# One core, attention then two MLPs: loads issued further ahead, splits and sink additions moved inside a step, a block's last down product carried into the next block

### Which function is being tuned?

```python
# q, k, v: [4, 8, 768, 64] float32; n_sink = 4, window = 128
def _attn_ref(q, k, v, n_sink, window):
    scores = scale * np.matmul(q, k.transpose(0, 1, 3, 2))
    keep = (pos[None, :] < n_sink) | ((rel >= 0) & (rel < window))     # rel = query - key
    scores = np.where(keep, scores, -1e9)
    ...                                                                # softmax over keys
    return np.matmul(a, v)

def reference(...):
    x = attention output as [3072, 512]
    h = np.maximum(x @ w_in, 0.0)                                      # w_in [512, 2048]
    x = h * h @ w_out                                                  # w_out [2048, 512]
    # 8 experts, each token goes to the one with the largest logit
    e_idx = np.argmax(x @ w_gate, axis=1)
    for e in range(8):
        h = np.maximum(x[mask] @ w1[e], 0.0)                           # w1 [8, 512, 1024]
        out[mask] = gate_w[mask] * eom[mask, e] * (h @ w2[e])          # w2 [8, 1024, 512]
```

### What does the change do?

Transfers: SP issues a unit's q and k before the v of the unit two earlier instead of one earlier in the head; from block 1 on the order of the q/k and v transfers is as before, written one unit ahead, and `load_vs` comes two units later. In the head the first `split_v` comes after the first normalisation (DVE) and the first exponentials (ACT). GpSimd's constants are made after the first unit of block 0 rather than after unit 0, and the waits on them follow. Weight pieces of the dense MLP are requested at the end of a step, one piece further ahead. In each step of `block_of`, `split_qk` on ACT and DVE and the first sink addition `x_whole` on DVE come before the second `hidden` instead of after it. The last down product of block t comes in the first step of block t+1, after the transposes; `rows_out(t)`, which copies that block's sums out of PSUM on ACT, comes in that step too, after `split_qk`, before the second `hidden`.

```diff
@@ SP
-            load_v(0)
+            sp.dma_start(raw_v[:, :, :], v_in[0:1].rearrange("a p b d -> p (a b) d")).then_inc(v_raw, 16)
...
+            load_qk(2)
+            load_v(1)
+            load_qk(3)
+
             def loads_of(b, last=False):
+                ahead = 4 if isinstance(b, int) and b == 0 else 3
                 for h in range(H):
                     n = H * b + h
+                    if not (ahead == 4 and h > 4):
+                        if not (last and h + 3 >= H):
+                            load_qk(n + ahead)
+                    elif h > 5:
+                        load_qk(n + 3)
                     if not (last and h + 2 >= H):
-                        load_qk(n + 2)
-                    if not (last and h + 1 >= H):
-                        load_v(n + 1)
-                    if not last and h == 5:
+                        load_v(n + 2)
+                    if not last and h == 6:
                         load_vs(b + 1)
@@ POOL
             cut_pt(0)
-            made(pool.memset(mask0[:, :], 0.0))
...
-            pool.sem_inc(const_dve, 1)
+            def constants():
+                made(pool.memset(mask0[:, :], 0.0))
...
+                pool.sem_inc(const_dve, 1)
...
                         cut_pt(n)
+                    if not lead and i == 0:
+                        constants()
@@ PE block_of
                     if js[0] > 0:
                         mlp_down(t, js[0] - 1)
+                    elif lead:
+                        mlp_down(t - 1, NJ - 1)
...
-                mlp_down(t, NJ - 1)
+                if isinstance(t, int) and t == NB - 1:
+                    mlp_down(t, NJ - 1)
 
             head()
+            block_of(0, 0, route=False)
             pe.wait_ge(wg_in, 16)
             pe.wait_ge(const_dve, 1)
-            block_of(0, 0, route=False)
@@ ACT head
                 split_qk(0)
-                split_v(0)
                 split_qk(1)
                 exps_all(0)
+                split_v(0)
                 split_vs(0)
...
                         mlp_weights_hi(HEAD_PIECES[u])
-                        load_piece(HEAD_PIECES[u] + STAGED - 1)
+                    if u - 1 in HEAD_PIECES:
+                        load_piece(HEAD_PIECES[u - 1] + STAGED)
@@ ACT block_of
                     for k in BLOCK_PIECES.get(i, ()) if lead == 0 else ():
-                        load_piece(k + STAGED - 1)
                         mlp_weights_hi(k)
+                    if split:
+                        split_qk(n + 2)
+                    if route and i == 0:
+                        rows_out(t - 1)
                     if len(js) > 1:
                         hidden(t, js[1])
-                    if split:
-                        split_qk(n + 2)
...
                         split_v(n + 1)
-                if not (isinstance(t, int) and t == NB - 1):
-                    rows_out(t)
+                    for k in BLOCK_PIECES.get(i, ()) if lead == 0 else ():
+                        load_piece(k + STAGED)
@@ DVE block_of
                     if more:
+                        if lead == 0 and u == H - 1:
+                            dve.wait_ge(masks_ready, 3)
                         merge(m, 0, after)
...
+                    if split:
+                        split_qk(n + 2)
+                    if ends in (0, 1):
+                        x_whole(t + 1, 2 * ends, up[0])
                     if len(js) > 1:
                         hidden(t, js[1])
-                    if split:
-                        split_qk(n + 2)
                     if att and u == 2:
                         split_vs(t + 1)
-                    if ends in (0, 1):
-                        x_whole(t + 1, 2 * ends, up[0])
@@ DVE
             head()
-            dve.wait_ge(masks_ready, 3)
+            block_of(0, 0, route=False)
             dve.wait_ge(const_dve, 1)
-            block_of(0, 0, route=False)
```

More of the change, by code:

```diff
@@ L499, in _ @@
-            made(pool.tensor_copy(tokens[:, :], table[:, 1, 0:QB]))
-            pool.sem_inc(const_dve, 1)
+            def constants():
+                made(pool.memset(mask0[:, :], 0.0))
+                made(pool.affine_select(out=mask0[:, :], in_=mask0[:, :], compare_op=ALU.is_ge, fill=NEG, base=0,
+                                        pattern=[[-1, P]], channel_multiplier=1))
+                made(pool.affine_select(out=mask0[:, :], in_=mask0[:, :], compare_op=ALU.is_ge, fill=NEG, base=window - 1,
+                                        pattern=[[1, P]], channel_multiplier=-1))
+                if n_sink:
+                    made(pool.memset(mask0[:, 0:n_sink], NEG))
+                made(pool.memset(mask1[:, :], 0.0))
+                made(pool.affine_select(out=mask1[:, :], in_=mask1[:, :], compare_op=ALU.is_ge, fill=NEG, base=0,
+                                        pattern=[[-1, SINK]], channel_multiplier=1))
+                pool.sem_inc(masks_ready, 1)
+                made(pool.memset(ones_b[:, :], 1.0))
+                made(pool.affine_select(out=before_b[:, :], in_=ones_b[:, :], compare_op=ALU.is_gt, fill=0.0, base=0,
+                                        pattern=[[1, P]], channel_multiplier=-1))
+                made(pool.memset(ones8[:, :], 1.0))
+                made(pool.memset(seen[:, :], 0.0))
+                made(pool.iota(tiles_i[:, :], pattern=[[1, E]], base=0, channel_multiplier=0))
+                for q in range(QB):
+                    made(pool.tensor_copy(iota_e[:, q, :], tiles_i[:, :]))
+                made(pool.iota(table[:, 0, :], pattern=[[REGION, E]], base=0, channel_multiplier=0))
+                for q in range(QB):
+                    made(pool.tensor_copy(region0[:, q, :], table[:, 0, :]))
+                made(pool.iota(table[:, 1, 0:QB], pattern=[[P, QB]], base=0, channel_multiplier=1))
+                made(pool.tensor_copy(tokens[:, :], table[:, 1, 0:QB]))
+                pool.sem_inc(const_dve, 1)
```

### What did one profiled run look like?

The page is one execution under the profiler, slowest core; times in us unless marked ns, Lnnn a source line. Parts: engine busy times, 40 slices in busy tenths (PEclk is TensorE's granted clock), DMA queues, the critical chain, the costliest instruction groups (busy, mean ns, idle before and its releaser), DMA issues.

```text
span 1224.2 us, 18750 instructions
## 1 busy us (share of the span) xinstructions
PE 1104.7 (90%) x5816; PEld 949.3 (78%) x5817; DVE 735.5 (60%) x1828; ACT 545.1 (45%) x1207; POOL 230.1 (19%) x352
## 2 busy tenths in 40 slices
PE   3468899999998999999999999984989999899996
PEld 3357788978987988988988988973867778677875
DVE  4777787777776777777777673354373422635222
ACT  4455655455445445445445443243363322634221
POOL 3322121231231222132132130022000000000000
PEclk9999999999999999999999999996989999999998
DMA  4234422122121221212212103027373411541110
GB/s 150 86 97 131 131 76 60 57 77 60 49 85 42 68 74 51 68 51 74 64 53 76 58 23 147 1 78 240 140 234 117 163 52 34 195 146 37 35 49 20
DMA packets 40751, 105.56 MB, mean 86 GB/s; under 512 B 5662, under 2 KB 13854, under 8 KB 40672
## 3 DMA queue, kind: packets, MB, share of 16 engines
q1 hardware_dynamic: 26016, 53.95, 14.4%
q10 hardware_dynamic: 9936, 36.18, 8.8%
q0 software_dynamic: 4720, 14.46, 3.1%
HBM read 89.85 MB, written 15.76 MB: 86 GB/s over the span
## 4 chain that ended last, share of the span: by engine, by line
PE 69%; DVE 14%; ACT 7%; issue 5%; DMA 2%; POOL 2%; ACTq 1%; DVEq 0%; POOLq 0%; SPq 0%
PE triple L639 17%; PE triple L653 15%; PE triple L817 12%; PE double L840 12%; PE double L579 3%; PE triple L827 2%; PE triple L611 2%; PE double L668 1%; DVE kl L1119 1%; DVE r L1216 1%; DVE qk L1118 1%; DVE wset L1112 1%; DVE xsum L1207 1%; PE triple L806 1%; ACT wset L871 1%
## 5 line engine op out<-in xcount | busy, mean ns | idle before, releaser
L639 PE MATMUL triple<-xthi,wset 128*128 128x384 f32 x1024 | 291.2, 345 | 11.3 <-DVE xsum L1207 9.4
L653 PE MATMUL triple<-wset,h2hi 128*128 128x512 f32 x768 | 249.2, 405 | 0.5 <-DVE h2lo L1218 0.5
L639 PEld LDWEIGHTS triple<-xthi,wset 128*128 128x128 f32 x1024 | 189.8, 190 | 18.9 <-DVE xsum L1207 12.0
L840 PE MATMUL double<-wset,eht 128*128 128x512 f32 x672 | 176.6, 403 | 0.2
L817 PE MATMUL triple<-wset,ext 128*128 128x512 f32 x672 | 173.9, 409 | 1.6 <-DVE ext L1437 1.6
L639 PE MATMUL triple<-xtlo,wset 128*128 128x384 f32 x512 | 173.8, 340 | 0.0
L653 PEld LDWEIGHTS triple<-wset,h2hi 128*128 128x128 f32 x768 | 137.6, 190 | 25.5 <-DVE h2lo L1218 1.2
L817 PEld LDWEIGHTS triple<-wset,ext 128*128 128x128 f32 x672 | 128.6, 195 | 30.6 <-issue 1.9
L653 PE MATMUL triple<-wset,h2lo 128*128 128x512 f32 x384 | 152.1, 396 | 0.0
L935 ACT ACTIVATE r<-triple 128x384 f32<-128x384 f32 x128 | 62.9, 491 | 183.5 <-PE triple L639 182.9
L840 PEld LDWEIGHTS double<-wset,eht 128*128 128x128 f32 x672 | 122.5, 190 | 27.4 <-issue 3.0
(11 more groups left out here) (171 smaller groups left out, 1689.1 us busy)
## 6 DMA issues: line engine op xcount, KB each, us to landing
raw_qk<-qk SPq DMA_DIRECT2D x64, 454.0 KB, 3.3
stage<-w_exp ACTq DMA_DIRECT2D x56, 512.0 KB, 5.4
raw_v<-v SPq DMA_DIRECT2D x64, 128.0 KB, 2.7
xg<-expert_rows SPq DMA_DIRECT2D x29, 257.0 KB, 2.7
mlp_stage<-w_mlp ACTq DMA_DIRECT2D x13, 512.0 KB, 3.6
stage<-w_exp SPq DMA_DIRECT2D x8, 512.0 KB, 6.5
raw_vs<-vs SPq DMA_DIRECT2D x8, 256.0 KB, 3.3
expert_rows<-pad_row POOLq DMA_DIRECT2D x7, 257.0 KB, 5.1
```

The source lines that it names most:

```text
L639: mm = pe.matmul(up[j % 2][:, 0:BT], w_in[:, a, j // 2, c, P * (j % 2):P * (j % 2) + P], xt[par][b][:, c, :], start=c == 0 and (a, b) == P ...
L653: mm = pe.matmul(acc[q][:, :], h2[a][:, j % 2, P * q:P * q + P], w_out[:, b, j, :], start=j == 0 and (a, b) == PASSES[0], stop=j == NJ - 1 ...
L840: mm = pe.matmul(yps[:, :], eht[a][:, P * c:P * c + P], w2[par][:, b, c, :], start=c == 0 and (a, b) == PASSES[0], stop=c == FC - 1 and (a ...
```

### How fast was the old version?

| what | before |
|---|---|
| time, median of 3 runs | 1223.02 us (1221.62 to 1223.79) |
| the profiled execution's own time, its span | 1225.79 us, 1224.2 us |
| PE, DVE, ACT, POOL busy, share of the span | 90%, 60%, 45%, 19% |
| PE busy in 0 to 84 us (head) | 40.3 us |
| PE and DVE busy in 84 to 180 us (block 0) | 82.8 us, 78.6 us |
| mean of one DVE operation on a hidden piece, L1216 and L1218 | 554 ns, 644 ns |
| one ACT split of q and k, L887 | 0.95 us |
| granted TensorE clock, mean of the span | 0.977 |

### Faster or slower?

Faster: a run takes 1.6% less time than it did.

The changed kernel takes 1203.47 us, median of 4 runs (1201.88 to 1204.93), against 1223.40 us of the kernel before on the same chip (four runs; the 1223.02 us above are the median of three of them): 19.9 us less, ratio 0.9836 with a 95% interval of 0.9822 to 0.9850. The profiled execution has a span of 1202.4 us beside 1224.2 us before.

What follows compares the result with a forecast made beforehand. The prediction took TensorE to bound the blocks and the chain through all engines the head; 2.5 + 7 + 4 - 3 = 10.5 us won gave 1212.5 us, range 1203 to 1221.

Steps and rivals of the forecast that it cites:

- Head: Before block 0: moving GpSimd's constants lets its cut and the values product of unit 1 come about 2.5 us earlier.
- the early transfers of q and k: In the head: claimed to win nothing, because the wait for unit 2's transfer stays.
- TensorE's wait for the sink addition: Seventh step of a block, six joints, 9.4 us: the addition overtakes one hidden piece, about 1.1 us each, 7 us won.
- Block 0: Scores wait 7.9 us for the split of k; it comes 1.2 us earlier, VectorE nearly full, half counted: 4 us won.
- Carried down product: Seven block joints: fills the wait for the exponentials but brings a 1.4 us wait for the copy out; 3 us lost.
- The longer wait of a sink product for its relu: Counted with the carried down product: a sink product waits 0.4 us longer for its relu.
- The strongest way to the other side: Each joint: copy out 4 us late, granted clock lowered there, all gains eaten, 1228 us; no chance of its own given.

### Why was the prediction right about the direction and half the size?

The main cause is two moves that add up. The order inside a step (the split of q and k and the first sink addition ahead of the second hidden piece), put alone into the kernel before, won 9.8 us (1223.30 to 1213.55 us), all of it in blocks 1 to 6. The place of the weight requests, put alone into the kernel before, won 7.7 us (1223.30 to 1215.59 us), nearly all of it in block 0. The constants are worth 2.1 to 3.0 us, the carried down product next to nothing. That makes about 20 us; 19.9 us were measured. The sum fits better than its parts are known: the 95% intervals are 7.7 to 14.7 us for the order and 5.3 to 12.1 us for the requests.

The prediction added 2.5 us for the head, 7 us for the sink addition and 4 us for block 0, and took off 3 us for the carried product: 10.5 us. It was short by 9.4 us, and 1203.47 us lies only 0.5 us inside the fast end of its range.

- **Head, 2.5 us from moving GpSimd's constants: right.** With the constants alone put back the first relu of block 0, where the head ends, came 2.5 us later and the time rose from 1203.47 to 1206.51 us. That the early transfers of q and k win nothing was right as far as the runs show. With the constants early the head took 82.04 us with the transfers as changed, and 81.47, 82.66 and 82.68 us with the transfers as before.
- **TensorE's wait for the sink addition, 9.4 us at six joints (a joint is where one block ends and the next begins), 7 us of it won by making the addition earlier: right, and the order as a whole was worth some 3 us more.** The wait itself went from 9.4 to 3.0 us, 6.4 us. The same reordering shortened the wait for the exponentials too, from 14.9 to 12.0 us when put in alone, which the prediction did not count. Of the 10.9 us by which blocks 1 to 6 became shorter with the order alone, 6.8 us are idle time of TensorE. The other 4.1 us are busy time, most of it two short stretches at 1.2 GHz that the kernel before had there and the other did not, as far as one trace of each can tell. The sink addition and the split of q and k moved together in every run, so their shares are read from waits and not from runs.
- **Block 0, 4 us because the split of q and k comes earlier in its step: this is the step that failed.** The reason was wrong and the size too small. The prediction saw 7.9 us of waits for the split of k and put them down to VectorE being nearly full. VectorE was busy 78.6 of 96 us and in part waiting: in four steps the request for a further weight piece stood on ScalarE's queue between the two weight splits, and it waited for VectorE's low part of the first piece. So the two engines worked in turn, 5.04 us for a pair instead of 3.44 us. With the earlier split alone block 0 took 128.66 us against 128.71 us before: nothing. With the requests moved alone it took 121.13 us. Four times 1.6 us is 6.4 us, an estimate from those rows; 7.6 us were measured. The diff had the moved request in it, and the prediction never priced it. The profile also had the sign: the waits of ScalarE and VectorE for each other's weight parts, 6.7 and 6.0 us in four steps each, stood beside the busy shares.
- **Carried down product, 3 us lost: the mechanism was right, the size off; it cost next to nothing.** The prediction had it exchange the wait for the exponentials for one for the copy out of PSUM, of 1.4 us a joint. The copy was waited for 6.6 us in six joints, 1.1 us each. With the carry put back the kernel took 1203.00 us beside 1203.47 us, so what went and what came are nearly alike. The longer wait of a sink product for its relu, which the prediction put down here, did come, 0.3 us each (1.5 us, 5 times), but it belongs to the order: it is the same with the carry put back and with the order alone in the kernel before.
- **The strongest way to the other side, the copy out coming 4 us late at each joint with a lower clock: did not happen.** Its longest wait was 1.5 us, and the granted clock of blocks 1 to 6 was 1.00 after and 0.99 before. The 1228 us given for it do not follow from the prediction's terms: 4 us at seven joints are 28 us, which against the 13.5 us won elsewhere gives 1237.5 us.

One thing was not foreseen at all: the carry is nearly neutral only with the new order. With the order put back and the carry kept the kernel took 1219.57 us, 16.1 us more than the changed one, while the order alone wins 9.8 us on the old placement. The difference is 6.3 us by the medians and 4.4 us by the ratios. The traces agree: behind the head the kernel with the order put back took 1138.4 us, and the kernel before with the requests moved, which has neither the new order nor the carry, 1132.6 us, 5.8 us less. Part of the reason is seen: the block's last down product had also covered the sink additions, and without it TensorE waits for them 12 times, 14.1 us in all, instead of 7 times and 10.3 us, and for the low part of the next block's input 6.8 instead of 1.5 us. But it waits 9.5 us less for the exponentials, so these waits do not add up to the 5.8 us; and these two kernels also differ in the order of the transfers and the place of the constants. No run put the carry alone into the kernel before.

In the Trainium skill, the page "DMA: Bandwidth & Descriptors", section "Rules for kernel authors", advises to issue a transfer early, compute, and wait for it late. Here the trace shows its limit: the request of the kernel before came early in the step, but brought a wait of its own into a queue that also computes, and putting it later won 7.7 us. The page "Perfetto Trace Analysis" of the Trainium skill, section "Optimization Strategy", says that a kernel can have stretches with different limits and that the gaps of the limiting engine are to be traced in each. The trace agrees: the same reordering won 10.9 us in blocks 1 to 6 and nothing in block 0.

### What carries over to other kernels?

A transfer issued from an engine that also computes is an instruction in that engine's queue, and the wait in front of it holds up the computing behind it; look for such a pair of engines that wait for each other in turn, even where neither looks idle, and put the request behind the work that it does not need. A wait that disappears is no gain until the run shows it: the wait for the exponentials fell from 11.2 to 2.8 us by the carry and the time stayed. Before moving work away from a joint, ask what it was covering there: the same carry cost next to nothing with one order of the additions and, as far as these runs tell, some 4 to 6 us with the other.

### What did the runs show of the hardware that was not expected?

In the profiled execution of the kernel with the requests put back, TensorE's granted clock fell at 22.6 us to half, the level of 1.2 GHz, and stayed there for most of the head. The stretches below are of that execution, then of the changed kernel; the third column from the end is the granted clock.
```profile
12.00:22.60 10.60, 5.62 (x26) 4.59 (x25) 8.61 (x19) 5.58 (x18) 3.73 (x5) 1.00 0.35 105
20.00:40.00 20.00, 8.71 (x36) 7.16 (x36) 13.66 (x29) 9.56 (x29) 5.96 (x10) 0.56 0.19 60
40.00:60.00 20.00, 10.58 (x41) 8.42 (x40) 12.08 (x25) 7.81 (x22) 6.75 (x11) 0.50 0.30 92
60.00:80.00 20.00, 11.32 (x42) 8.89 (x40) 14.47 (x30) 10.64 (x29) 4.30 (x8) 0.57 0.26 77
```
```profile
12.00:22.60 10.60, 5.87 (x25) 4.88 (x24) 8.66 (x21) 5.58 (x18) 3.82 (x5) 1.00 0.33 103
20.00:80.00 60.00, 31.12 (x115) 24.87 (x115) 40.55 (x83) 28.02 (x79) 17.01 (x28) 1.00 0.28 85
```
Before the clock fell TensorE was busy 5.62 of 10.60 us, in the changed kernel, whose clock stayed up, 5.87 us: these sums hardly tell the two apart. No cost of the low clock shows: the first relu of block 0 came at 79.89 us there, and at 79.57, 79.86 and 80.25 us in three kernels that also make the constants late and had the full clock from 20 to 80 us. TensorE is busy for about half of the head only, 31.12 of 60 us in the last row, and most of its waiting there, 35.3 us in nine waits of the changed kernel, ends with VectorE's split of k. So the mean clock of that execution, 0.955, looks like a reason for a slower run and is hardly one: two others of the same kernel, at 0.979 and 0.977, took 1210.46 and 1210.44 us beside its 1211.78 us.

Otherwise the spread between executions of one program goes with the granted clock. Of the eleven of the kernel before that were run beside the put-backs, the shortest span, 1219.9 us, has the mean clock 0.979 and the longest, 1224.6 us, 0.974.

The landing of a transfer in the first 15 us differs between executions by up to a microsecond or so: ScalarE's third split of q and k, which waits for it, began at 14.21 us in the kernel before, at 13.55 us in a kernel whose head is the same program, and at 12.95 us in the kernel that differs from it only in later weight requests, the first of them at 37.42 us. A difference of that size in the head of a single trace carries no cause.
